# Attention into two MoE layers: maxima placed by VectorE through a mask, rotary on VectorE, near scores of two heads side by side

### What does this kernel compute?

```python
def _attn_ref(q, k, v):
    ...
    q_rot, k_rot = (rotate(q), rotate(k))      # x1*cos - x2*sin, x1*sin + x2*cos
    scores = np.matmul(q_rot, k_rot.transpose(0, 1, 3, 2)) / np.sqrt(D)
    scores = scores - np.max(scores, axis=-1, keepdims=True)
    attn = np.exp(scores)
    attn = attn / (np.sum(attn, axis=-1, keepdims=True) + 1e-09)
    return np.matmul(attn, v)

x = attn_out.transpose(0, 2, 1, 3).reshape(B * S, H * D)
h = x @ moe_w_in;   x = (h - np.tanh(h)) @ moe_w_out
h = x @ moe2_w_in;  out = (h * (1.0 / (1.0 + np.exp(-1.702 * h)))) @ moe2_w_out
```

### What was edited?

- The rotary operations of all pairs move from GpSimd to VectorE; GpSimd makes the mask, clears the tiles at the start and keeps the normalisation.
- The transposed maxima are no longer copied by ScalarE and placed by DMA. VectorE multiplies them, broadcast over five blocks of 128 columns, by a mask of five rows by 640 that is one where the block is the row's own, and writes the result into five rows of `q_max`, which meet five rows of ones in `k_one`.
- The near scores of a pair's two heads are made in the same step, from the high parts alone, each from its own 64 rows. All ten tiles of the next pair are made in steps 3 to 7 of a pair's ten, and both transposes follow in step 8.
- VectorE's order of work and the place of ScalarE's high parts (now at t = 0 and 1) follow that.

```diff
+NEAR_AT = 3
 
 
 def ring_order():
 
     order = []
-    for h in range(-2, NHEADS):
-        now, ahead = h >= 0, 0 <= h + 1 < NHEADS
-        for t in range(TILES):
-            if now:
-                order.append(("S", h, t))
-            if ahead and t < 2:
-                order += [("M", h + 1, 2 * t + 1), ("M", h + 1, 2 * t + 2)]
-            if ahead and t == 2:
-                order.append(("R", h + 1, 0))
-        if h + 2 < NHEADS:
-            order.append(("M", h + 2, 0))
+    for pair in range(-1, PAIRS):
+        for n in range(2 * TILES):
+            if pair >= 0:
+                order.append(("S", 2 * pair + n // TILES, n % TILES))
+            if pair + 1 < PAIRS and NEAR_AT <= n < NEAR_AT + TILES:
+                order += [("M", 2 * pair + 2 + a, n - NEAR_AT) for a in range(2)]
+            if pair + 1 < PAIRS and n == NEAR_AT + TILES:
+                order += [("R", 2 * pair + 2 + a, 0) for a in range(2)]
...
+        tile_mask = g_raw[0:TILES, :, :].rearrange("p a n -> p (a n)")[:, 0:PADDED].rearrange("p (t n) -> p t n", t=TILES)
...
-        q_max = [sb(f"q_max{j}", [P, SEQ], F32R, one_stack) for j in range(4)]
+        q_max = [sb(f"q_max{j}", [P, PADDED], F32R, one_stack) for j in range(4)]
-        max_rows = [sb(f"max_rows{j}", [P, P], F32R, one_stack) for j in range(2)]
...
+        def near_count(h, t):
+
+            return h // 2 * 2 * TILES + 2 * t + h % 2 + 1
+
+        def max_rows(a):
+
+            return slice(HD, HD + TILES) if a == 0 else slice(0, TILES)
...
-            def place_maxima(h):
-                row = q_max[h % 4][one_row(h % 2), :].bitcast(F32)
-                sp.wait_ge(row_done, h + 1)
-                sp.dma_start(row[:, 0:FULL * P].rearrange("o (t n) -> o t n", t=FULL),
-                             max_rows[h % 2][0:FULL, :].bitcast(F32)).then_inc(row_in[h % 4], 16)
-                sp.dma_start(row[:, FULL * P:SEQ], max_rows[h % 2][FULL:TILES, 0:TAIL].bitcast(F32)).then_inc(row_in[h % 4], 16)
...
-            def rope(t, pair):
-                par, at = pair % 2, ((pair - 1) * 2 + "kq".index(t)) * 2 + 1
-                pool.wait_ge(loaded[t][par], (pair // 2 + 1) * 80)
-                nc.gpsimd.tensor_tensor(turned[t][par][:, :], turned[t][par][:, :], sin_sb[:, :], ALU.mult).then_inc(pool_chain, 1)
-                nc.gpsimd.tensor_tensor(raw[t][par][:, :], raw[t][par][:, :], cos_sb[:, :], ALU.mult).then_inc(pool_chain, 1)
-                pool.wait_ge(pool_chain, at + 2)
-                nc.gpsimd.tensor_tensor(raw[t][par][:, :], raw[t][par][:, :], turned[t][par][:, :],
-                                        ALU.add).then_inc(k_roped if t == "k" else q_roped, 1)
+            nc.gpsimd.memset(tile_mask, 0.0).then_inc(pool_chain, 1)
+            pool.wait_ge(pool_chain, 2)
+            nc.gpsimd.affine_select(out=tile_mask, in_=tile_mask, compare_op=ALU.not_equal, fill=1.0,
+                                    base=0, pattern=[[-1, TILES], [0, P]], channel_multiplier=1).then_inc(pool_chain, 1)
+            for j in range(4):
+                nc.gpsimd.memset(k_one[j][:, :].bitcast(F32), 0.0)
+                nc.gpsimd.memset(q_max[j][:, :].bitcast(F32), 0.0)
+                nc.gpsimd.memset(k_hl[j][:, SEQ:PADDED].bitcast(F32), 0.0)
+                nc.gpsimd.memset(q_hh[j][:, SEQ:PADDED].bitcast(F32), 0.0).then_inc(cleared, 1)
+            for j in range(2):
+                for a in range(2):
+                    nc.gpsimd.memset(v_one[j][:, a, 0:FULL, (1 - a) * HD:(2 - a) * HD], 1.0)
+                nc.gpsimd.memset(v_one[j][:, :, FULL, :], 0.0).then_inc(cleared, 1)
...
-            pool.wait_ge(consts_in, 32)
-            rope("k", 1)
-            rope("q", 1)
-            for pair in range(PAIRS):
-                if pair + 2 < PAIRS:
-                    rope("k", pair + 2)
-                    rope("q", pair + 2)
-                if pair:
-                    normalise(pair - 1)
+            for pair in range(PAIRS - 1):
+                normalise(pair)
             normalise(PAIRS - 1)
...
-            def near_scores(h, t):
-
-                slot_free("M", h, t)
+            def near_scores(pair, t):
+
+                heads = (2 * pair, 2 * pair + 1)
+                for h in heads:
+                    slot_free("M", h, t)
                 if t == 0:
-                    pe.wait_ge(q_copied[h % 4], h // 4 * 16 + 16)
-                    pe.wait_ge(k_lo_done, h + 1)
-                slot = slot_halves(slot_of("M", h, t))
+                    pe.wait_ge(k_hi_done, 2 * pair + 2)
+                    pe.wait_ge(q_hi_done, 2 * pair + 2)
                 for b in range(2):
-                    last = nc.tensor.matmul(slot[:, b, :], q_hh[h % 4][:, t * P:(t + 1) * P],
-                                            k_hl[h % 4][:, b * HALF:(b + 1) * HALF], start=True, stop=True)
-                last.then_inc(m_ready, 1)
+                    for h in heads:
+                        last = nc.tensor.matmul(slot_halves(slot_of("M", h, t))[:, b, :], q_hh[h % 4][own(h % 2), t * P:(t + 1) * P],
+                                                k_hl[h % 4][own(h % 2), b * HALF:(b + 1) * HALF], start=True, stop=True)
+                        if b:
+                            last.then_inc(m_ready, 1)
 
             def maxima_across(h):
                 slot_free("R", h)
-                pe.wait_ge(max_done, (h + 1) * TILES)
+                pe.wait_ge(max_done, near_count(h, TILES - 1))
                 nc.tensor.transpose(slot_of("R", h)[0:TILES, 0, 0:P], neg_max[h % 2][:, :], ident[:, :]).then_inc(r_ready, 1)
 
             def scores(h, t):
 
                 slot_free("S", h, t)
                 if t == 0:
-                    pe.wait_ge(k_copied[h % 4], h // 4 * 16 + 16)
+                    pe.wait_ge(k_lo_done, h + 1)
+                    pe.wait_ge(q_copied[h % 4], h // 4 * 16 + 16)
                 slot = slot_halves(slot_of("S", h, t))
-                keys, rows = slice(t * P, (t + 1) * P), slice(0, HD + 1 if h % 2 == 0 else P)
+                keys, rows = slice(t * P, (t + 1) * P), slice(0, HD + TILES if h % 2 == 0 else P)
                 for b in range(2):
                     nc.tensor.matmul(slot[:, b, :], k_hl[h % 4][:, keys], q_hh[h % 4][:, b * HALF:(b + 1) * HALF],
                                      start=True, stop=False)
                 if t == 0:
                     pe.wait_ge(q_lo_done, h + 1)
-                    pe.wait_ge(row_in[h % 4], h // 4 * 32 + 32)
+                    pe.wait_ge(k_copied[h % 4], h // 4 * 16 + 16)
+                    pe.wait_ge(row_done, h + 1)
                 for b in range(2):
                     last = nc.tensor.matmul(slot[:, b, :], k_one[h % 4][rows, keys],
                                             q_max[h % 4][rows, b * HALF:(b + 1) * HALF], start=False, stop=True)
...
-            for h in range(-2, NHEADS):
-                now, ahead = h >= 0, 0 <= h + 1 < NHEADS
-                for t in range(TILES):
-                    g = h * TILES + t - PV_LAG
-                    if now:
-                        scores(h, t)
-                    if now and g >= 0:
+            for pair in range(-1, PAIRS):
+                for n in range(2 * TILES):
+                    g = pair * 2 * TILES + n - PV_LAG
+                    if pair >= 0:
+                        scores(2 * pair + n // TILES, n % TILES)
+                    if g >= 0:
                         probs_v(g)
-                    if ahead and t < 2:
-                        near_scores(h + 1, 2 * t + 1)
-                        near_scores(h + 1, 2 * t + 2)
-                    if ahead and t == 2:
-                        maxima_across(h + 1)
-                if h + 2 < NHEADS:
-                    near_scores(h + 2, 0)
+                    if pair + 1 < PAIRS and NEAR_AT <= n < NEAR_AT + TILES:
+                        near_scores(pair + 1, n - NEAR_AT)
+                    if pair + 1 < PAIRS and n == NEAR_AT + TILES:
+                        maxima_across(2 * pair + 2)
+                        maxima_across(2 * pair + 3)
...
-            def row(h):
-                act.wait_ge(r_ready, h + 1)
-                if h >= 2:
-                    act.wait_ge(row_in[(h - 2) % 4], (h - 2) // 4 * 32 + 32)
-                nc.scalar.activation(max_rows[h % 2][0:TILES, :], slot_of("R", h)[0:TILES, 0, 0:P], ACT.Copy).then_inc(row_done, 1)
-
...
-                        if t == 3:
+                        if t == 0:
                             keys_hi(h + PREPARED)
-                        if t == 4:
+                        if t == 1:
                             queries_hi(h + PREPARED)
             copy_pv(NHEADS - 1)
...
+            def rope(t, pair):
+                par, at = pair % 2, pair * 4 + (2 if t == "k" else 4)
+                dve.wait_ge(loaded[t][par], (pair // 2 + 1) * 80)
+                nc.vector.tensor_tensor(turned[t][par][:, :], turned[t][par][:, :], sin_sb[:, :], ALU.mult).then_inc(dve_chain, 1)
```

(123 more changed lines are left out.)

### What did one profiled run look like?

The page is one execution under the profiler, slowest core; times in us unless marked ns, Lnnn a source line. Parts: engine busy times, 40 slices in busy tenths (PEclk is TensorE's granted clock), DMA queues, the critical chain, the costliest instruction groups (busy, mean ns, idle before and its releaser), DMA issues.

```text
span 1198.9 us, 15185 instructions
## 1 busy us (share of the span) xinstructions
PE 1116.5 (93%) x5952; PEld 1027.7 (86%) x5952; DVE 486.7 (41%) x781; ACT 434.4 (36%) x779; POOL 182.8 (15%) x128
## 2 busy tenths in 40 slices
PE   1998897688789999999999999999999999999998
PEld 1776775577678999999999999999999999999997
DVE  8555454456553552333332333346432232333322
ACT  1554553345545442223222232345322222323222
POOL 4545643365351100000000000000000000000000
PEclk9999998899989999999999999999999999999999
DMA  6354355535531530000000000034100000000000
GB/s 168 90 131 128 101 141 159 126 109 135 148 105 51 170 124 27 28 27 27 27 2 27 27 27 27 27 114 129 47 2 26 27 27 27 27 27 1 27 1 27
DMA packets 80134, 79.92 MB, mean 67 GB/s; under 512 B 31296, under 2 KB 57024, under 8 KB 80064
## 3 DMA queue, kind: packets, MB, share of 16 engines
q1 hardware_dynamic: 80064, 78.96, 23.1%
HBM read 55.12 MB, written 14.23 MB: 58 GB/s over the span
## 4 chain that ended last, share of the span: by engine, by line
PE 79%; SPq 8%; DVE 6%; DMA 2%; issue 2%; ACT 2%; ACTq 0%; DVEq 0%
PE PS L499 33%; PE PS L517 17%; PE PS L514 17%; PE PS L463 7%; SPq L205 3%; PE PS L451 2%; DMA q_max<-max_rows 2%; PE PS L428 2%; DVE q_max L726 2%; PE PS L445 2%; DVE neg_max L716 1%; SPq L252 1%; SPq L202 1%; DVE k_hl L721 1%; SPq L229 1%
## 5 line engine op out<-in xcount | busy, mean ns | idle before, releaser
L499 PE MATMUL PS<-x_hi,w_parts 128*128 128x384 f32 x1536 | 423.2, 336 | 0.0
L499 PEld LDWEIGHTS PS<-x_hi,w_parts 128*128 128x128 f32 x1536 | 280.5, 188 | 4.3
L770 DVE TENSOR_TENSOR g_raw<-PS,act_t 128x384 f32<-128x384 f32 x192 | 107.1, 558 | 400.0 <-ACT act_t L638 202.0
L499 PE MATMUL PS<-x_lo,w_parts 128*128 128x384 f32 x768 | 257.2, 335 | 0.0
L514 PE MATMUL PS<-g_hi,w_parts 128*128 128x384 f32 x768 | 210.4, 334 | 0.8 <-DVE g_lo L775 0.8
L517 PE MATMUL PS<-w_parts,g_hi 128*128 128x512 f32 x576 | 195.1, 393 | 1.0 <-DVE y_sb L784 0.8
L463 PE MATMUL PS<-probs,v_one 128*128 128x288 f32 x640 | 189.6, 420 | 0.3 <-ACT pv_sb L559 0.3
L551 ACT ACTIVATE probs<-PS 128x576 f32<-128x576 f32 x160 | 104.0, 650 | 156.7 <-PE PS L451 153.4
L775 DVE TENSOR_TENSOR g_lo<-g_raw,g_hi 128x384 fp32r<-128x384 f32 x192 | 107.9, 562 | 113.7 <-ACT g_hi L645 113.7
L716 DVE TENSOR_REDUCE neg_max<-PS 128x1 f32<-128x576 f32 x160 | 114.6, 751 | 82.7 <-PE PS L428 82.0
L499 PEld LDWEIGHTS PS<-x_lo,w_parts 128*128 128x128 f32 x768 | 144.1, 188 | 4.2
(11 more groups left out here) (59 smaller groups left out, 822.8 us busy)
## 6 DMA issues: line engine op xcount, KB each, us to landing
x_raw<-x_scratch SPq DMA_DIRECT2D x12, 768.0 KB, 4.5
raw_w<-moe_w_in_dram SPq DMA_DIRECT2D x32, 256.0 KB, 3.0
raw_w<-moe_w_out_dram SPq DMA_DIRECT2D x32, 256.0 KB, 3.4
raw_k<-k_dram SPq DMA_DIRECT2D x16, 288.0 KB, 3.5
turned_k<-k_dram SPq DMA_DIRECT2D x64, 72.0 KB, 3.2
raw_q<-q_dram SPq DMA_DIRECT2D x16, 288.0 KB, 3.6
turned_q<-q_dram SPq DMA_DIRECT2D x64, 72.0 KB, 3.4
k_one<-k_hl SPq DMA_DIRECT2D x32, 144.0 KB, 2.4
```

The source lines that it names most:

```text
L499: last = nc.tensor.matmul(h_banks[j % 2], w_parts[j][:, w, c * P:(c + 1) * P], x[par][:, c, :], start=(c == 0 and w == 0 and x is x_hi), s ...
L770: nc.vector.tensor_tensor(g_raw[:, j % 2, :], h_banks[j % 2], act_t[:, j % 2, :], ALU.subtract if m == 0 else ALU.mult).then_inc(g_done, 1)
```

### What were the times without the change?

| | |
|---|---|
| time, median of 3 (lowest, highest) | 1200.87 us (1200.31, 1201.25) |
| the profiled execution's own time | 1200.76 us |
| its span in the profile | 1198.9 us |
| granted TensorE clock, mean | 0.984 |
| PE busy over the span | 1116.5 us (93%) |
| DVE, ACT, POOL busy | 486.7, 434.4, 182.8 us |

### What happened to the run time?

Change in run time: -2.4%.

| | before | changed |
|---|---|---|
| time, median (lowest, highest), 4 runs each | 1201.06 us (1200.31, 1205.39) | 1173.28 us (1171.51, 1174.26) |
| ratio, 95% interval | | 0.976 (0.9733 to 0.9787) |
| span of the profiled execution | 1198.9 us | 1172.3 us |
| granted TensorE clock, mean | 0.984 | 0.994 |
| DVE busy, POOL busy over the span | 486.7, 182.8 us | 555.6, 56.7 us |

The kernel became faster by 27.8 us. The 49.4 us that TensorE waited for the row of maxima are gone; in their place TensorE waits for VectorE's row maxima ahead of the near scores. The first fence holds four rows of the waits of the changed kernel, 30 to 400 us, and the second one row of its groups by line, 40 to 340 us (busy, mean ns of one, idle before).

The account below looks back on a forecast made before the run. VectorE was to become the limit in attention: 14 pairs at 20.5 us (287 us), last two 33, early cuts 6, so 326 against 357 us; of this gain of 31 the start returns 6, net about 25: 1176 us, range 1156 to 1196.

Parts of the forecast that it names:

- TensorE waits for the row of maxima, and the change removes the wait: In attention, TensorE waits 49.4 us for the maxima row a DMA writes behind a long SyncE queue; the change removes this.
- VectorE becomes the limit of a pair: In attention, VectorE's work of 16.2 us a pair plus its idle time makes 20 us, 20.5 us with GpSimd's contention.
- The start gives back 6 us: At the start, memsets, ten maxima before the first score and ScalarE's cut awaiting pair 1's rotary cost 6 us.
- ScalarE's wait of 13.4 us for the second pair's rotary: At the start, ScalarE's cut of head 2, before the first exp, needs pair 1's rotary, now after the placement; no separate size.
- the 287 forecast: In attention, 14 pairs at 20.5 us each were to take 287 us.
- the first head, the last two pairs and the early cuts: In attention outside the 14 pairs: the last two pairs 33 us, the early weight and x cuts 6 us.
- Near scores side by side save perhaps 1 us a pair: In attention, making the near scores of a pair's two heads side by side saves perhaps 1 us a pair.
- Contention could make VectorE's operations run at 1.83 us, and the kernel slower: In attention, VectorE's operations mostly at 1.83 us: a pair takes 23 us, the kernel about 1212 us; slower given 0.08.

### Why the time fell by 28 us, and what of the prediction held

**Main cause.** The change took 27.8 us off (1201.06 to 1173.28 us), and the cause is that the row of maxima no longer goes through SyncE's queue behind loads. TensorE had waited 49.4 us for that row in the trace before. There the row was ready 8 us before SyncE issued its transfer (203.7 and 211.77 us). With the placement moved to VectorE and nothing else changed, the kernel took 1157.95 us, 42 us less than the 1200.02 us of the kernel before beside it, and the wait for the row was gone; a part of the 42 us is the granted clock, which was 0.984 before and 0.997 with the placement moved. The rest of the change gives about 15 of these back. With VectorE placing the maxima in all four kernels, the times are:

| | rotary on GpSimd | rotary on VectorE |
|---|---|---|
| order by heads, near scores over 128 rows | 1157.95 us | 1159.50 us |
| order by pairs, near scores side by side | 1183.65 us | 1173.28 us |

The lower row is dearer by 26 and by 14 us. It stands for the order by pairs, the side-by-side near scores, the memsets on GpSimd and the earlier place of ScalarE's high parts together; these were not run apart, so that the order is what costs is argued from the traces and not shown. They have this: the ten maxima of one pair lie in a row on VectorE, and all its other work (placements, splits, six rotary operations) has to fit into the steps between, where TensorE needs less time than VectorE. In the changed kernel VectorE works without a gap for 10.7 us, TensorE then sits idle for 0.62 us in front of its second near step in a quiet pair and 23.1 us in 14 pairs (before: 3.2 us of such waits from 30 to 400 us), and an undisturbed pair takes some 20 us. With the rotary products left out the pair takes 19.1 us, these waits are 7.5 us, and the kernel takes 1151.84 us.

The order by pairs is also a second, partial cure for the old wait. With the changed kernel kept and only the maxima placed by DMA again, the kernel took 1176.98 us: the transposes now come after the loads have left the queue, and the wait is 20.2 us in all instead of 49.4, 1.35 us a pair. So placement by VectorE and the order by pairs work on the same wait. The first ends it at a small price (TensorE's waits for row maxima rose from 3.2 to 19.1 us), the second shrinks it at a larger one.

**"TensorE waits for the row of maxima, and the change removes the wait": held**, as shown.

**"VectorE becomes the limit of a pair": held, with another limit close below.** VectorE's turn was summed from single durations to 20 us, 20.5 with contention. Measured in a quiet stretch it is 19.8 us, and over 14 pairs 21.1 us on average, so the term was about 9 us too small in all. The excess lies in a few pairs, such as one of 26.2 us (head copies at 189.04 and 215.21 us). In it VectorE waited 0.86 us for a load of keys, two rotary operations ran at 1.96 and 1.85 us beside GpSimd's normalisation, TensorE then waited 4.3 us, and the granted clock of the stretch from 200 to 250 us was 0.93. The slow rotary operations are not all of it: with the rotary products left out this pair still took 27.0 us, and VectorE waited there 1.78 and 1.50 us for loads of keys and queries. But taking 2.9 us a pair from VectorE brought only 18 us over the 14 pairs, not 41. The near steps, 2.16 us each, come next: five of them and five others of 1.5 us make 18.3 us, an estimate to which the transposes come, and the pair took 19.1 us.

**"The start gives back 6 us": failed.** It gave back 0.6 us at most. The first exp came at 32.32 us instead of 31.68, and the first finished head was copied at 45.11 us instead of 45.13. GpSimd's and VectorE's memsets were done at 9.98 us, and the first rotary operation, which VectorE did before too, started at 9.90 us against 9.93, so they delayed nothing. And since GpSimd no longer ran rotary operations beside them, VectorE's first splits took 0.75 us where they had taken 1.84, and the near scores began at 16.33 instead of 19.74 us. This paid for the later steps, among them ScalarE's wait of 13.4 us for the second pair's rotary, which had been seen rightly. That 1176 us was forecast and 1173.28 measured is in part luck, since three errors cancelled. From the first exp to the last the forecast had 326 us and the trace has 330.2 (32.32 to 362.50 us): the 14 pairs took 9 us more than the 287 forecast, and the rest, the first head, the last two pairs and the early cuts, 34 us instead of 39. The start took 5 us less than forecast.

**"Near scores side by side save perhaps 1 us a pair": failed in the time, though TensorE's work did shrink.** A step with two near tiles, read from exp to exp, takes 2.16 us in the changed kernel (124.16 to 126.32 us), and 2.03 us over 128 rows, with the placement alone moved (110.15 to 112.18 us). The near group itself is shorter: from its start to the next matmul 0.46 us (122.85 to 123.31 us in the changed kernel), against 0.75 us over 128 rows (110.70 to 111.45 us), which over five steps would be 1.4 us a pair. It is lost in the exchange with VectorE. The weight load of a near group waits 0.39 us for the maxima of the step before, VectorE waits 0.74 us for the near scores and needs 1.42 us for two maxima, and 0.74 and 1.42 are the 2.16 us of the step. Making the matmuls head by head changed nothing (1173.93 us).

The first fence is the kernel with the placement alone moved, the second the changed kernel:

```profile
110.70 0.90 PE L421 MATMUL PS<-k_hl,q_hh 128*128 128x288 f32 x4
...
111.45 0.43 PE L438 MATMUL PS<-q_hh,k_hl 128*128 128x288 f32 x2
```

```profile
122.85 0.53 PE L418 MATMUL PS<-k_hl,q_hh 64*128 64x288 f32 x4
...
123.31 0.54 PE L437 MATMUL PS<-q_hh,k_hl 128*128 128x288 f32 x2
```

After the near groups the weight load of the next matmul waits up to 0.3 us, 12.3 us in 72 times, a gap that is inside the 0.46 us; over 128 rows such waits are 0.2 us in all (both from 40 to 340 us). The Trainium skill's page "TensorEngine Tiling (Array Packing)", Key Properties, says that changing the tiling mode drains the engine, and this trace agrees with such a gap, 0.17 us on average.

**"Contention could make VectorE's operations run at 1.83 us, and the kernel slower": hardly in the changed kernel, but real.** The 1.83 us that it went by was a split's, which takes 0.75 us alone, and not that of the product of 0.73 us named beside it. In the changed kernel splits averaged 0.85 and 0.83 us. With the rotary back on GpSimd in this order, the splits averaged 1.51 and 1.69 us, and the kernel took 1183.65 us, 10 us more than the changed one and still under the time before. The reductions, which read PSUM, kept 0.75 us, and the placement, with one operand in SBUF, 0.81. The Trainium skill's page "GPSIMD Engine Reference", Specifications, says that GpSimd shares its SBUF interfaces with VectorE and contends with instructions that have two SBUF inputs; by that rule splits suffer and maxima do not, and the traces agree.

### What carries over to other kernels?

When an engine waits for a small DMA, look first at what stands ahead of it in the issuing queue: here the row was ready 8 us before its transfer was issued, an engine's copy removed the wait, and a quiet place in the queue shrank it from 49.4 to 20.2 us. Try each part of a compound change alone, since parts that cure the same wait do not add up, and one may only cost. Before moving work to an engine, look at its gaps and not at its busy share: six rotary operations a pair on VectorE cost 1.5 to 3 us in all when split over two heads' gaps, while the order that bunches VectorE's work, with what came with it, cost 14 us. And work that is taken from one of two engines in an exchange, as the near matmuls here, is worth nothing while the other sets the step.

### What did the hardware show unexpectedly?

- A multiplication that spreads five rows of 128 over 5 by 640 from PSUM through a mask took 811 to 816 ns in all 32 uses, and 811 to 817 ns in the two kernels where VectorE placed the maxima and GpSimd did the rotary.
- Even a tiny operation of 128 by 9 elements on VectorE took 1.28 us beside GpSimd's rotary and 0.17 us without it, with one input in SBUF and a constant.
- Four matmuls of 64 rows and 288 columns, on alternating halves or half by half, took the same 0.46 us to the next matmul, and their four weight loads, 0.19 us each on average, 0.30 us together; over 128 rows the four matmuls took 0.75 us and their weight loads 0.70 us.
